# Attention scores formed in both orientations, with shift and mask as accumulated products

**Profiler page.** The page is one execution under the profiler, slowest core; times in us unless marked ns, Lnnn a source line. Parts: engine busy times, 40 slices in busy tenths (PEclk is TensorE's granted clock), DMA queues, the critical chain, the costliest instruction groups (busy, mean ns, idle before and its releaser), DMA issues.

```text
span 1166.6 us, 21183 instructions
## 1 busy us (share of the span) xinstructions
PE 1110.7 (95%) x6070; PEld 923.7 (79%) x6072; DVE 789.0 (68%) x1240; ACT 609.6 (52%) x1370; POOL 174.8 (15%) x201
## 2 busy tenths in 40 slices
PE   7999999935899999999999999999999999999998
PEld 4888888823788888888877788888888888888886
DVE  2578888887652521222224999988888898888986
ACT  2456666713342422222214766776776766766764
POOL 2033200036222311222122451000000000000000
PEclk8589999967899999999999999999999999999999
DMA  8367765442435111111124100200200200100000
GB/s 164 93 146 186 166 150 148 102 167 81 153 126 188 42 39 45 44 42 39 37 100 146 37 1 1 72 0 0 72 0 0 72 0 0 54 0 0 37 1 37
DMA packets 121709, 81.25 MB, mean 70 GB/s; under 512 B 99470, under 2 KB 100206, under 8 KB 121680
## 3 DMA queue, kind: packets, MB, share of 16 engines
q1 hardware_dynamic: 116416, 64.64, 19.7%
q0 software_dynamic: 5264, 16.26, 4.8%
HBM read 62.78 MB, written 19.40 MB: 70 GB/s over the span
## 4 chain that ended last, share of the span: by engine, by line
PE 90%; DVE 5%; SPq 2%; DMA 2%; issue 1%; ACT 0%; DVEq 0%; POOL 0%; POOLq 0%
PE ps L1551 7%; PE ps L1553 7%; PE ps L1552 7%; PE ps L1537 7%; PE ps L1539 7%; PE ps L1538 7%; PE ps L1308 6%; PE ps L1464 4%; PE ps L1466 4%; PE ps L1465 4%; PE ps L1443 4%; PE ps L1445 4%; PE ps L1444 4%; PE ps L1327 4%; PE ps L1347 2%; PE ps L1317 2%
## 5 line engine op out<-in xcount | busy, mean ns | idle before, releaser
L1551 PE MATMUL ps<-wout_hi,gT_hi 128*128 128x512 f32 x384 | 151.5, 394 | 2.1 <-DVE gT_lo L1214 2.1
L1553 PE MATMUL ps<-wout_hi,gT_lo 128*128 128x512 f32 x384 | 149.7, 390 | 0.0
L1552 PE MATMUL ps<-wout_lo,gT_hi 128*128 128x512 f32 x384 | 149.5, 389 | 0.0
L833 ACT ACTIVATE den<-ps 128x512 f32<-128x512 f32 x96 | 57.5, 598 | 159.0 <-PE ps L1539 159.0
L1537 PE MATMUL ps<-x2T_hi,win_hi 128*128 (+1 forms) x336 | 130.9, 390 | 0.9 <-DVE num L1193 0.9
L1539 PE MATMUL ps<-x2T_hi,win_lo 128*128 (+1 forms) x336 | 130.8, 389 | 0.0
L1538 PE MATMUL ps<-x2T_lo,win_hi 128*128 (+1 forms) x336 | 130.7, 389 | 0.0
L727 ACT ACTIVATE probs<-masked,negmax 96x128 f32<-96x128 f32 x256 | 99.1, 388 | 16.6 <-DVE negmax L916 16.6
L1087 DVE TENSOR_TENSOR xT_lo<-ps,xT_hi 128x512 fp32r<-128x512 f32 x27 | 18.6, 690 | 118.3 <-ACT xT_hi L771 118.3
L1187 DVE TENSOR_TENSOR num<-num,ps 128x512 f32<-128x512 f32 x96 | 65.8, 685 | 44.3 <-ACT num L834 44.2
L778 ACT ACTIVATE hT_hi<-ps 128x512 fp32r<-128x512 f32 x52 | 30.8, 597 | 116.3 <-PE ps L1453 66.1
(11 more groups left out here) (198 smaller groups left out, 2454.6 us busy)
## 6 DMA issues: line engine op xcount, KB each, us to landing
w_raw<-moe_w SPq DMA_DIRECT2D x32, 512.0 KB, 6.1
k_in<-k SPq DMA_DIRECT2D x32, 240.0 KB
v_in<-v SPq DMA_DIRECT2D x32, 240.0 KB
q_in<-q SPq DMA_DIRECT2D x32, 192.0 KB
x_rows<-x_sb SPq DMA_DIRECT2D x32, 192.0 KB, 3.0
out<-out_sb SPq DMA_DIRECT2D x24, 256.0 KB, 2.1
x_raw<-y_rows SPq DMA_DIRECT2D x22, 256.0 KB, 2.7
wout_raw<-moe_w_out SPq DMA_DIRECT2D x4, 1024.0 KB, 7.8
```

Of the source, the lines that this page charges most:

```text
L1551: mm(bank, gT_hi[:, gs, tok], wout_hi[:, f, :], start=f == 0, stop=False, skip_group_check=True)
L1552: mm(bank, gT_hi[:, gs, tok], wout_lo[:, f, :], start=False, stop=False, skip_group_check=True)
L1553: last = mm(bank, gT_lo[:, gs, tok], wout_hi[:, f, :], start=False, stop=f == FD - 1, skip_group_check=True)
```

**Timings so far.**

- time, median of three: 1161.02 us
- profiled execution: 1168.43 us (span 1166.6 us, mean granted TensorE clock 0.962)
- busy TensorE, VectorE, ScalarE, GpSimd: 1110.7, 789.0, 609.6, 174.8 us
- chain that ended last, TensorE's share: 90%
- DMA packets: 121709, of them 99470 under 512 B

**Reference program.**

```python
# attention: batch 4, 8 heads, 768 positions, head width 64, 8 memory keys
for c in range(nc):                       # chunks of 32 queries, 16 keys left, 8 right
    k_full = concat(mem_k, k[:, :, l_start:r_end]); v_full = concat(mem_v, ...)
    scores = scale * matmul(q_c, k_full.T)
    scores = scores - max(scores, axis=-1)
    a = exp(scores)
    a = a / (sum(a, axis=-1) + 1e-09)
    out[c] = matmul(a, v_full)
# then, on 3072 rows of 512: a top-1 mixture of 8 experts (gate, relu(x @ w1) @ w2),
# then a two-layer network with a rational function between its products
```

**Patch.** The host now hands over queries and keys already transposed, one array per block with two heads on the 128 partitions, and v with a column of ones per head. Scores are formed twice. With queries on partitions they are added, in PSUM, to a product that puts the mask there, and VectorE takes the maximum from PSUM. The negated maximum, split into two bf16 parts, is transposed by one product. With keys on partitions the scores are added to by one bf16 product per head that brings the shift and the mask, and ScalarE takes the exponential of four heads at once, straight into the layout that the product with v needs; the column of ones gives the sum. The transposes of queries, keys and probabilities and their evacuations go. Consecutive heads now alternate between the two halves of the partitions and between two PSUM banks; before, four heads on the same half followed one another. The gate's product has rows as its stationary operand. The loops of the attention stage are unrolled, and there are four buffers where there were two for loads and row stores. In the diff below, lines that fall out of the engines' programs are left out: they are the functions shown above.

```diff
-WARM_UP = 12
-FILL = (4, 4)
+WARM_UP = 16
+FILL = {-1: 6, 0: 6}
+QK_SLOTS, V_SLOTS, X_SLOTS = 4, 4, 4
+KINDS = 3
+AUG = 2 * HEADS + CPB
 ...
+def kind_of(n):
+    return 0 if n % BPS == 0 else KINDS - 1 if n % BPS == BPS - 1 else 1
 ...
+def selectors():
+    sel = np.zeros((AUG, KINDS, HEADS, KEYS), np.float32)
+    for at in range(HEADS):
+        sel[at, :, at, :] = 1
+        sel[HEADS + at, :, at, :] = 1
+    for kind, j in enumerate((0, 1, BPS - 1)):
+        w = window_start(j)
+        for c in range(CPB):
+            first = j * QB + c * CHUNK
+            lo, hi = max(0, first - LEFT), min(SEQ, first + CHUNK + RIGHT)
+            sel[2 * HEADS + c, kind, :, NMEM:] = NEG
+            sel[2 * HEADS + c, kind, :, NMEM + lo - w:NMEM + hi - w] = 0
+    small = np.zeros((P, 2 * QB), np.float32)
+    for c in range(CPB):
+        small[2 * HEADS + c, c * CHUNK:(c + 1) * CHUNK] = 1
+    small[:QB, QB:] = np.eye(QB)
+    return bf16_bits(sel.reshape(AUG, -1)), bf16_bits(small)
 ...
+        def load_qk(n):
+            if n >= QK_SLOTS:
+                sp.wait_ge(st_done, 2 * (n - QK_SLOTS) + 2)
+            sp.dma_start(qk_in[:, n % QK_SLOTS, :], qk[n, :, :]).then_inc(qk_inn[n % QK_SLOTS], 16)
+        def load_v(n):
+            if n >= V_SLOTS:
+                sp.wait_ge(pv_done, n - V_SLOTS + 1)
+            sp.dma_start(v_in[:, n % V_SLOTS, :, :].rearrange("p h d -> p (h d)"), v[n, :, :]).then_inc(v_inn[n % V_SLOTS], 16)
+        def store_x(n):
+            sp.wait_ge(x_done, n + 1)
+            sp.dma_start(x_rows[n * QB:(n + 1) * QB, :], x_sb[:, n % X_SLOTS, :]).then_inc(x_stored[n % X_SLOTS], 16)
+        load_qk(0)
+        sp.dma_start(small[:, :], small_bits.bitcast(BF16)).then_inc(small_in_a, 16)
+        sp.wait_ge(sel_zero, 1)
+        sp.dma_start(sel[0:AUG, :, :, :].rearrange("p w h k -> p (w h k)"), sel_bits.bitcast(BF16)).then_inc(sel_in, 16)
+        load_qk(1)
 ...
+        nc.gpsimd.memset(sel[:, :, :, :], 0.0).then_inc(sel_zero, 1)
         load_win(0, 0)
         load_win(1, 1)
         for n in range(DC * per_c):
             c, piece, s = n // per_c, n % per_c, n % 2
             cols = slice(piece * WPIECE, (piece + 1) * WPIECE)
             if n >= 2:
 ...
+                pool.wait_ge(pv_done, 2 * n - 3)
 ...
+        def nmT_evac(n):
+            act.wait_ge(nmT_done, n + 1)
+            if n < 2:
+                act.wait_ge(aug_set, n + 1)
+            nc.scalar.activation(aug[0:2 * HEADS, n % 2, :], ps[0:2 * HEADS, PL, NMT], ACT.Copy).then_inc(nmT_out, 1)
+        def exps(n):
+            if n >= 2:
                 act.wait_ge(pv_done, n - 1)
 ...
+            for half in range(2):
+                act.wait_ge(st_done, 2 * n + half + 1)
+                nc.scalar.activation(pT[:, n % 2, half * HH:(half + 1) * HH, :], ps[:, PST0 + half, 0:HH * QB], ACT.Exp,
+                                     scale=float(DH) ** -0.5).then_inc(exp_done, 1)
+        def xTg_evac(n):
+            act.wait_ge(xTg_done, n + 1)
+            if n >= 2:
+                act.wait_ge(gate_done, n - 1)
+            nc.scalar.activation(xTg[:, n % 2, :, :], ps[:, PX, 0:DC * QB], ACT.Copy).then_inc(xTg_out, 1)
+        for n in range(-1, NB):
+            if is_block(n + 1):
+                nmT_evac(n + 1)
+                exps(n + 1)
+            if is_block(n):
+                xTg_evac(n)
 ...
+        dve.wait_ge(small_in_a, 16)
+        for s in range(2):
+            V.tensor_copy(aug[:, s, :], small[:, 0:QB]).then_inc(aug_set, 1)
+        def maxima(n):
+            for half in range(2):
+                dve.wait_ge(s_done, 2 * n + half + 1)
+                V.tensor_reduce(negmax[:, half * HH:(half + 1) * HH], ps[0:QB, PS0 + half, :].rearrange("p (h k) -> p h k", h=HH),
+                                AX.X, ALU.max, negate=True).then_inc(negmax_done, 1)
+            dve.wait_ge(negmax_done, 2 * n + 2)
+            if n >= 1:
+                dve.wait_ge(nmT_done, n)
+            V.tensor_copy(nm[:, 0, :], negmax[:, :]).then_inc(nm_done, 1)
+            dve.wait_ge(nm_done, 2 * n + 1)
+            V.tensor_tensor(nm[:, 1, :], negmax[:, :], nm[:, 0, :], ALU.subtract).then_inc(nm_done, 1)
+        def normalise(n):
+            heads = [QB, 2, HH, DH]
+            pv = ps[0:QB, PV0:PV0 + 2, 0:HH * VW].rearrange("p b (h d) -> p b h d", d=VW)
+            by_head = rden[:, n % 2, :].rearrange("p (b h) -> p b h", b=2)
+            dve.wait_ge(pv_done, n + 1)
+            V.tensor_scalar(by_head, pv[:, :, :, DH], 1e-9, None, ALU.add).then_inc(den_step, 1)
             dve.wait_ge(den_step, 2 * n + 1)
 ...
+            V.reciprocal(rden[:, n % 2, :], rden[:, n % 2, :]).then_inc(den_step, 1)
             dve.wait_ge(den_step, 2 * n + 2)
 ...
+            if n >= X_SLOTS:
+                dve.wait_ge(x_stored[n % X_SLOTS], 16 * (n // X_SLOTS))
+                dve.wait_ge(xTg_done, n - X_SLOTS + 1)
+            V.tensor_tensor(x_sb[:, n % X_SLOTS, :].rearrange("p (b h d) -> p b h d", b=2, h=HH), pv[:, :, :, 0:DH],
+                            by_head.rearrange("p b (h o) -> p b h o", o=1).to_broadcast(heads), ALU.mult).then_inc(x_done, 1)
+        for n in range(-2, NB):
+            if is_block(n):
+                normalise(n)
+            if is_block(n + 2):
+                maxima(n + 2)
 ...
-        products_of_zeros(WARM_UP)
 ...
+        def mask_to_scores(n):
+            if n == 0:
+                pe.wait_ge(sel_in, 16)
+                pe.wait_ge(small_in_a, 16)
+            if n >= 1:
+                pe.wait_ge(nm_done, 2 * n)
             for half in range(2):
 ...
+                mm(ps[0:QB, PS0 + half, :], small[:, 0:QB], sel[:, kind_of(n), 0:HH, :].rearrange("p h k -> p (h k)"),
+                   start=True, stop=False, skip_group_check=True)
+        def scores(n):
+            pe.wait_ge(qk_inn[n % QK_SLOTS], 16 * (n // QK_SLOTS) + 16)
+            for i in range(HEADS):
+                ins = mm(ps[0:QB, PS0 + i % 2, (i // 2) * KEYS:(i // 2 + 1) * KEYS], qT(n, i), kT(n, i),
+                         start=False, stop=True, skip_group_check=True)
+                if i >= HEADS - 2:
+                    ins.then_inc(s_done, 1)
+        def scores_T(n):
+            for i in range(HEADS):
+                mm(ps[:, PST0 + i % 2, (i // 2) * QB:(i // 2 + 1) * QB], kT(n, i), qT(n, i),
+                   start=i < 2, stop=False, skip_group_check=True)
+        def negmax_T(n):
+            pe.wait_ge(nm_done, 2 * n + 2)
+            if n >= 1:
+                pe.wait_ge(nmT_out, n)
+            mm(ps[0:2 * HEADS, PL, NMT], nm[:, :, :].rearrange("p v h -> p (v h)"), small[0:QB, QB:2 * QB],
+               start=True, stop=True, skip_group_check=True).then_inc(nmT_done, 1)
+        def shift_scores_T(n):
+            pe.wait_ge(nmT_out, n + 1)
+            for half in range(2):
+                for i in range(HH):
+                    last = mm(ps[:, PST0 + half, i * QB:(i + 1) * QB], sel[:, kind_of(n), half * HH + i, :], aug[:, n % 2, :],
+                              start=False, stop=True, skip_group_check=True)
+                last.then_inc(st_done, 1)
+        def pv(n):
+            pe.wait_ge(v_inn[n % V_SLOTS], 16 * (n // V_SLOTS) + 16)
+            if n >= 1:
                 pe.wait_ge(x_done, n)
 ...
+            for half in range(2):
+                pe.wait_ge(exp_done, 2 * n + half + 1)
+                for i in range(HH):
+                    h = 2 * i + half
+                    last = mm(ps[0:QB, PV0 + h // HH, (h % HH) * VW:(h % HH + 1) * VW], pT[:, n % 2, half * HH + i, :],
+                              v_in[:, n % V_SLOTS, h, :], start=True, stop=True, skip_group_check=True)
             last.then_inc(pv_done, 1)
 ...
+        def x_transposes(n):
+            if n == 0:
+                pe.wait_ge(ident_in, 16)
             pe.wait_ge(x_done, n + 1)
 ...
+            if n >= 1:
                 pe.wait_ge(xTg_out, n)
             for c in range(DC):
 ...
+                last = T(ps[:, PX, c * QB:(c + 1) * QB], x_sb[:, n % X_SLOTS, c * P:(c + 1) * P], ident[0:QB, 0:QB])
             last.then_inc(xTg_done, 1)
         def gate_products(n):
+            if n == 0:
+                pe.wait_ge(wg_in, 16)
             pe.wait_ge(xTg_out, n + 1)
 ...
             for c in range(DC):
 ...
+                last = mm(ps[0:QB, PL, n * E:(n + 1) * E], xTg[:, n % 2, c, :], wg[:, c, :], start=c == 0, stop=c == DC - 1,
+                          skip_group_check=True)
             last.then_inc(gate_done, 1)
 ...
+        products_of_zeros(WARM_UP)
+        for n in range(-2, NB + 1):
+            products_of_zeros(FILL.get(n, 0))
+            if is_block(n):
+                pv(n)
+            if is_block(n + 1):
+                negmax_T(n + 1)
+            if is_block(n + 2):
+                mask_to_scores(n + 2)
+                scores(n + 2)
+            if is_block(n + 1):
+                scores_T(n + 1)
+                shift_scores_T(n + 1)
+            if is_block(n):
```

(210 more changed lines are left out.)

80 lines of the change are left out of this document (10 added, 70 removed).

**Predicted.** TensorE was taken to bound the attention stage: 6.2 - 1.6 + 0.1 + 1.1 - 0.15 = 5.65 us a block, about 18 us saved over 32 blocks, plus 15 us at the start; predicted 1128 us, range 1107 to 1160.

**After the run.** The kernel now needs 3.4% less time.

The changed kernel takes 1120.22 us (median of four runs, 1119.49 to 1121.59); the kernel before took 1158.43 us beside it (1153.73 to 1170.66). The ratio is 0.966, with a 95% interval of 0.958 to 0.973. Beside the experiments the kernel before took 1151.02 to 1155.49 us in executions with a granted clock of 0.973 to 0.981 and 1160.13 to 1169.9 us in those with 0.957 to 0.969, and its medians there, 1153.20 and 1152.11 us, are over the executions within 1.5% of the fastest. The profiled one (1168.43 us, clock 0.962) has 42.5 us of half clock at its start, so the two profiles differ by 48 us where the medians differ by 38; against the later medians the changed kernel's 1120.22 us is 32 to 33 us less.

A forecast was written before the change was run, and what follows sets the result against it.

The forecast's parts named there:

- a shorter block on TensorE: Attention stage: a block on TensorE falls from 6.2 to 5.65 us, so 32 blocks save about 18 us.
- a better start: Start of the kernel: TensorE's 4.76 us wait for keys and its half clock shrink, counted together as 15 us.
- this overlap: Attention scores: neighbouring heads' 64-row products on different partition halves run side by side, each set at best half of 2.08 us.
- the way to 1184 us: Attention stage: halves do not overlap, block about 7.4 us, costing 38 us against 15 saved; slower by over 2%: 0.11.
- both sets of scores: Attention block on TensorE: two sets of scores, side by side, counted together at 2.2 us.
- two mask products: Attention block on TensorE: two added products of 512 columns, estimated at 0.5 to 1.0 us, taken as 0.6.
- shift products and small transpose: Attention block on TensorE: eight short shift products and one small transpose added, taken as 0.5 us.
- gate, from 0.76: Attention block on TensorE: the gate's part was forecast to shorten the block by 0.15 us.
- fewer, larger loads: Start of the kernel: these should remove TensorE's 4.76 us wait for keys; 15 us counted for wait and clock together.

**Why the prediction was right.**

The forecast was 1128 us (1107 to 1160), faster, by a shorter block on TensorE and a better start. It came to 1120.22 us, with 38 us gained against the 1158.43 us measured beside it and 32 to 33 against later medians of the kernel before, 1153.20 and 1152.11 us. The mechanism was right; of the two terms one was too low and one too high, so that the total came out nearer than its parts, which is partly luck.

**The main cause is the order of the heads.** Products on 64 partitions, alternating between the lower and the upper half, run two at a time on TensorE. In the trace of the changed kernel 16 instructions of scores take 1.05 us where they took 2.08, and a second, transposed set costs 0.87 us. The starts show it directly: two neighbouring scores on different halves start 0.007 us apart and the next two 0.109 us after them, where in a kernel that keeps the halves apart a single one starts every 0.109 us. With the same products ordered so that the halves never meet, the two sets took 2.08 and 1.93 us, the block grew from 5.43 to 7.76 us, and the kernel took 1357.87 us; 32 x 2.33 = 75 us of that is the longer block, and most of the rest the clock, which fell to 1.2 GHz. With alternation alone put into the kernel before, scores formed once, it took 1131.38 us against 1153.20: 22 us, the larger part of the gain. The forecast rested on this overlap without a row that showed it. It named its absence as the way to 1184 us, a price that left out the clock. The Trainium skill, page "TensorE: Matmul & The Clock Gate", Part 3 (Packing small matmuls), says that products in different row groups run at the same time. The runs agree, with 2.08 us against 1.05.

**The sum of the block.** The forecast was 5.65 us, measured 5.43, from 6.24:

| term | forecast (us) | measured (us) |
|---|---|---|
| both sets of scores | 2.2 | 1.05 + 0.87 = 1.92 |
| two mask products | 0.6 | 0.56 |
| shift products and small transpose | 0.5 | 0.45 + 0.14 = 0.59 |
| gate, from 0.76 | 0.61 | 0.61 |
| row transposes, from 0.48 | unchanged | 0.35 |
| product with v, from 1.33 | unchanged | 1.41 |

The scores were counted 0.28 us too high: I had each set cost at least half of 2.08 us, but the transposed one, with 96 columns a product in place of 128, takes 0.87. The row transposes, counted as unchanged, are 0.13 us shorter. The forecast's column adds up to 5.72; its 5.65 comes from rounded sums. Thirty-two blocks save 32 x 0.81 = 26 us, where 18 were forecast.

**The start.** Fifteen us were counted for a wait of 4.76 us for keys and the half clock behind it. Beside the 26 us of the blocks, 12 of the 38 us are left, and 6 to 7 against the later medians. Moving five small loads out of the way in the kernel before, and nothing else, gave 8 us (1145.28 against 1153.20): TensorE's first long wait went, and the clock stayed at 2.4 GHz from 10 us on. The term was counted too high because its half clock, 17 us of it, was read from one execution of 1168.43 us with a granted clock of 0.962; others of the same kernel, with 0.973 to 0.981, were 13 to 17 us shorter. Alternating heads alone also took most of the half clock away, with a wait of 5.78 us still there: it ended by 30 us, where in the profile before it had lasted to 65.4. So this part of the gain can be had either way, and only once.

The changed kernel has the small loads later too. The forecast named "fewer, larger loads" as the reason, and that step is not borne out: the same moving helped with all the small rows kept. In the trace before, the queue spent 7.57 us on issuing one load of 16 values to 96 partitions, and the third block's keys stood behind it. The changed kernel gave part of it back: its first products wait 4.77 us for the table of selectors.

**Forming the scores twice is not what paid.** The kernel before, with alternating heads and the small loads moved, took 1127.12 us. The changed kernel's 1120.22 is 7 us less (the two were not run side by side, but no run of the one reaches a run of the other). In that kernel TensorE works about 5.28 us a block, less than the 5.43 of the changed one, but waits 0.33 us in each for ScalarE's exponential, which makes 5.61. Over 32 blocks 0.18 us would be 5.8 us, but the profiles show less of it: the last division of attention rows starts at 190.4 us in the changed kernel and at 194.9 in the other, 4.5 us apart; 3.4 us of these stand already at the first division (23.9 and 27.3 us). Another 2.7 us lie behind the last one (928.3 and 931.0 us to the end). So the transposed scores, the shift and mask as products and the host's layouts add work to TensorE and take a wait off it, which is worth some 5 us net at most. That this is due to the shorter ScalarE part (13.46 us in 50, against 33.33 before) and not to something else of the change was read from the traces, not tried alone.

**Where an expectation failed.** I had thought that heads grouped by fours would not overlap. They lost only 24 us (1144.64), since the engine started products of the next group, on the other half, before the last of the group ahead.

**What stays open.** Neighbouring heads write different banks as well as lying on different halves. The banks alone are not the cause: with the halves kept apart, a product that stayed on its half and changed its bank started 0.109 us after its neighbour, as within one bank. Whether halves that alternate within one bank would overlap was not tried. And why the clock fell under products that never overlap is not shown; the runs show only that it did.

**What to carry to other kernels.**

Where products contract over 64 rows, put neighbours in the instruction stream on different halves of the partitions, each half with a PSUM bank of its own as here, before thinking of new formulas: 2.08 us became 1.05 for a reordering. Read a queue's issue times at the start, since one load of many small pieces (7.57 us of issue) held back the loads that the first products needed. Before pricing a term of the clock from one profile, look at the granted clock of other executions: those of the kernel before, at 0.957 to 0.981, spread over 19 us. And when one engine's share shrinks, look for the wait that takes its place: with alternation alone it was ScalarE's exponential, 0.33 us a block.

**What the runs showed of the hardware.**

The clock of TensorE fell to 1.2 GHz while the engine was busy without a gap: with 64-row products that never overlap, after 92 us at 2.4 GHz, and it stayed down for 215 us and more (215.00 of 215.00 us busy). In the kernel before, in the profiled execution, it stayed at 1.2 GHz from 22.9 to 65.4 us, with 42.48 us busy; with its heads alternating it was back at 2.4 GHz by 30 us after a like wait. In the changed kernel, with the halves overlapping, it was at full for all of 15.8 to 180 us. The stretches of the kernel before and of the changed one:

```profile
22.90:65.40 42.50, 42.48 (x210) 36.48 (x211) 19.66 (x37) 16.41 (x73) 4.55 (x6) 0.50 0.47 104
...
15.80:180.00 164.20, 163.86 (x2120) 143.60 (x2120) 80.49 (x211) 44.48 (x119) 32.05 (x43) 1.00 0.64 185
```

The Trainium skill, page "TensorE: Matmul & The Clock Gate", Part 1 (The HAM clock gate), says that the clock follows how busy the engine has been; by these rows an engine that is busy by the profile can still lose it.

Products on different halves also start out of the program's order: with heads grouped by fours, the first of the transposed scores began at 105.02 us and a score that stands ahead of it at 105.12.
